# Constant products in TensorE's gaps during the first chunk's attention

## The chip, the cores and the metric

The kernel runs on one core of one Trainium2 chip. The metric is the device time of one launch in microseconds (us); lower is better. Three runs of the kernel before gave 825.18, 826.74 and 827.73 us, a median of 826.74 us. The profiled execution is a separate one and has its own time, given below.

## The reference

Three stages follow one another, on 2304 tokens of width 512 (4 sequences of 576 tokens, 8 heads of 64):

```
scores = scale * q @ k.T            # per sequence and head
scores = where(mask, scores, -1e9)  # heads 0-3: window of 32; heads 4-7: every 4th of 128
x = softmax(scores) @ v             # then heads side by side: x is 2304 x 512

h = x @ w_in                        # 512 -> 2048
x = (h * tanh(softplus(h))) @ w_out # 2048 -> 512

e = argmax(x @ w_gate); y = relu(x @ w1[e]) @ w2[e]   # 8 experts, 512 -> 1024 -> 512
out = softmax_weight(e) * sigmoid(x @ w_output_gate)[e] * y
```

Everything is float32. The large products are made as three single-pass products of a high and a low part of each operand (high x high, low x high, high x low).

## The kernel before

The tokens are worked in six chunks of 384. A chunk's attention consists of eight groups G of 96 queries, four heads and 128 keys each: four plain groups, then four of the dilated heads. For one group TensorE makes the scores (`scores`, line 373, into the PSUM tile `ps_s`), VectorE scales and masks them (`mask_scores`, 774) and finds the row maximum (779), ScalarE takes the exponentials with their sums (`probs_of`, 654 and 660), VectorE normalises (`normalise`, 785 and 787), TensorE transposes the result (`turn_probs`, 385, into `acc`), ScalarE copies it to SBUF (`copy_turned`, 667, tile `probsT`), TensorE multiplies by the values (`values`, 392), and VectorE splits the result into `xT_hi` and `xT_lo` (`split_x`, 807 and 809), which are the first product's operands.

In chunk 0 there is no other work to put between these steps. The order on TensorE is written out by hand: scores of groups 0 and 1, and then for G from 0 to 8: values of G-1, scores of G+2, transposes of G. (Group 8 is the first of the next chunk.) The score tile has one place, so scores of G+2 wait until VectorE has masked group G+1; masked scores have two places, so masking group G+2 waits until group G has been transposed. On VectorE the order of one pass is: mask and maximum of G+1, normalise G, split G-1. On ScalarE it is: exponentials of G, copy of the transposed G-1.

After that come six rounds, one per chunk, of sixteen steps: `gemm1` (line 408) makes a block of 128 hidden columns from `xT_hi`, `xT_lo` and the rounded `w_in` in twelve products, ScalarE and VectorE apply the activation in four and three instructions, GpSimd makes its low part `g_lo` (1094), and `gemm2` (423) adds the block's share of the second product in nine. The next chunk's attention is spread between these steps. The gate and the sending of tokens to the experts follow one chunk behind; then the experts run (lines 543 to 578). The first `gemm1` waits for the last `split_x` of chunk 0.

GpSimd's first work is to split five early weight blocks as they arrive (1087, 1089). The tile `g_hi` (three places of 128x384) is first written by the activation of the first round; `misc` and `ps_h` are PSUM banks, and `misc` also takes the exponentials of group 8, `ps_h` those of groups 0 to 7.

Of the kernel before, what the change touches and what calls it, by code (L numbers as in the profile page):

```python
# [5 lines left out]
F32 = mybir.dt.float32  # L6
# [14 lines left out]
P = 128  # L21
# [3 lines left out]
CHUNK = 384  # L25
# [4 lines left out]
NG = PLAIN + DIL  # L30
# [38 lines left out]
def steps_of(c):  # L69
    if c == NCHUNK - 1:  # L70
        return LAST_TURN_AT, LAST_LOGITS_AT, LAST_JOIN_AT, LAST_RANKS_AT
    return TURN_AT, LOGITS_AT, JOIN_AT, RANKS_AT
# [12 lines left out]
def build(nc, pack, masks, eye, tri, small, gates, sel, w_in, w_out, w1, w2, out):  # L85
# [5 lines left out]
    with ctx:  # L91
        def sem(name):
            return ctx.enter_context(nc.semaphore(name))

        def sb(name, shape, dt=F32, where=ctx):
            return where.enter_context(nc.sbuf_tensor(name, shape, dt))
# [18 lines left out]
        g_hi = sb("g_hi", [P, RING, CHUNK], F32R, phase1)  # L115
# [42 lines left out]
        ps_h = [ctx.enter_context(nc.psum_tensor(f"ps_h{i}", [P, 512], F32)) for i in range(2)]  # L158

        ps_s = ctx.enter_context(nc.psum_tensor("ps_s", [P, 2, 512], F32))  # L160
        misc = ctx.enter_context(nc.psum_tensor("misc", [P, 512], F32))
# [5 lines left out]
        consts_in = sem("consts_in")  # L167
        half_set = sem("half_set")
        zeroed = sem("zeroed")
        padded = sem("padded")  # L170
        w_raw = [sem(f"w_raw{i}") for i in range(2 * SET)]
        w_rounded = sem("w_rounded")
# [74 lines left out]
        def group_place(ring, weights, G):  # L247
            if AHEAD <= G < NG:
                at = (2 * SET - NG + G) * PIECE
                return weights[:, at:at + PIECE]  # L250
            return ring[:, G % AHEAD, :]

        def probs_place(G):
            return early_probs if G < NG and G % 2 else probs[:, :, :]
# [106 lines left out]
        def _(pe):  # L361
            def scores(G):
                qk = group_place(qkv, w_loaded, G)
                if AHEAD <= G < NG:
                    pe.wait_ge(early_in[G - AHEAD], 16)
                else:
                    pe.wait_ge(qkv_in[G % AHEAD], 16 if G < AHEAD else 16 * (G // AHEAD))
                if G > 0:
                    pe.wait_ge(masked, G)
                for pair in range(HG // 2):  # L370
                    for odd in range(2):
                        d = slice(odd * DH, (odd + 1) * DH)
                        mm = pe.matmul(ps_s[0:QP, odd, pair * P:(pair + 1) * P], qk[d, pair * QP:(pair + 1) * QP],  # L373
                                       qk[d, K_OFF + pair * P:K_OFF + (pair + 1) * P],
                                       start=True, stop=True, skip_group_check=True)
                mm.then_inc(scores_ready, 1)

            def turn_probs(G):
                pe.wait_ge(weights_ready, G + 1)
                if G > 0:  # L380
                    pe.wait_ge(probsT_copied, G)
                for h in range(HG):
                    at = T_OFF + h % 2 * QP
                    to = turned[:, h * QP:(h + 1) * QP] if G < NG else ps_s[:, h // 2, at:at + QP]
                    mm = pe.transpose(to, probs_place(G)[:, h, :], ident[0:QP, 0:QP])  # L385
                mm.then_inc(probsT_full, 1)
# [97 lines left out]
            def round_(c):  # L484
                turn_at, logits_at, join_at, ranks_at = steps_of(c)
                for st in range(NF):
# [24 lines left out]
                    if n >= LAG:  # L511
                        gemm2((n - LAG) // NF, (n - LAG) % NF)

            scores(0)
            scores(1)
            pe.wait_ge(ident_in, 16)
            for G in range(NG + 1):
                if G > 0:
                    if G > 2:
                        pe.wait_ge(xlo_done, G - 2)  # L520
                    values(G - 1, acc[(G - 1) % 2])
                if G + 2 <= NG:
                    scores(G + 2)
                if G < NG:
                    turn_probs(G)
            pe.wait_ge(consts_in, 16 * 4)
            for c in range(NCHUNK):
                round_(c)
# [546 lines left out]
        @block.gpsimd  # L1075
        def _(pool):
            def subtract_mlp(i):
                at = slice(W_ORDER[i] * PIECE, (W_ORDER[i] + 1) * PIECE)
                pool.wait_ge(w_rounded, i - W_EARLY + 1)
                nc.gpsimd.tensor_tensor(w_lo[:, at], w_loaded[:, at], w_hi[:, at].bitcast(F32),  # L1080
                                        ALU.subtract).then_inc(w_mlp_lo, 1)

            def split_early(i):

                at = slice(W_ORDER[i] * PIECE, (W_ORDER[i] + 1) * PIECE)
                pool.wait_ge(w_raw[i], 16)
                nc.gpsimd.tensor_copy(w_hi[:, at], w_loaded[:, at]).then_inc(early_rounded, 1)
                pool.wait_ge(early_rounded, i + 1)
                nc.gpsimd.tensor_tensor(w_lo[:, at], w_loaded[:, at], w_hi[:, at].bitcast(F32),
                                        ALU.subtract).then_inc(w_mlp_lo, 1)  # L1090

            def subtract_g(n):
                pool.wait_ge(g_hi_done, n + 1)
                nc.gpsimd.tensor_tensor(g_lo[:, n % RING, :], u_sb[:, n % RING, :], g_hi[:, n % RING, :].bitcast(F32),  # L1094
                                        ALU.subtract).then_inc(g_lo_done, 1)

            def dispatch(c):
                pool.wait_ge(pos_ready, c + 1)
                nc.gpsimd.sem_inc(turns, 1)
                for t in range(NT):  # L1100
                    nc.gpsimd.indirect_dma_start(out=xs, out_offset=bass.IndirectOffsetOnAxis(ap=pos_i[:, t:t + 1], axis=0),
                                                 in_=rows[:, t, :], in_offset=None).then_inc(dispatched, 16)

            def round_(c):
                for st in range(NF):
                    n = c * NF + st
                    G = NG * (c + 1) + st // 2
                    if n >= 1:
                        subtract_g(n - 1)
                    if c == 0 and W_EARLY + st < 2 * SET:  # L1110
                        subtract_mlp(W_EARLY + st)
                    if c > 0 and st == steps_of(c)[3] + 1:
                        dispatch(c - 1)

            for i in range(W_EARLY):
                split_early(i)
            for c in range(NCHUNK):
                round_(c)
            subtract_g(NCHUNK * NF - 1)

            def split_w1(e, pieces=range(KD)):
                for q in pieces:
                    at = bass.ds((e % 2) * SET * PIECE + q * PIECE, PIECE)
                    pool.wait_ge(w_hi_done, e * SET + q + 1)
                    nc.gpsimd.sem_inc(turns, 1)
                    nc.gpsimd.tensor_tensor(w_lo[:, at], stage[:, q, :], w_hi[:, at].bitcast(F32), ALU.subtract).then_inc(w1_lo, 1)  # L1126

            def write_tile(t):

                pool.wait_ge(y_ready, t + 2)  # L1130
                nc.gpsimd.sem_inc(turns, 1)
                nc.gpsimd.indirect_dma_start(out=out, out_offset=bass.IndirectOffsetOnAxis(ap=id_out[:, 0:1], axis=0),  # L1132
                                             in_=y_row[:, :], in_offset=None, bounds_check=N - 1,
                                             oob_is_err=False).then_inc(y_out, 16)
                pool.wait_ge(y_out, 16 * t + 16)
                nc.gpsimd.sem_inc(y_free, 1)

            def expert_tiles(e, more):
                tiles = pool.value_load(table[0:1, bass.ds(e, 1)], min_val=1, max_val=N // P)
                base = pool.value_load(table[0:1, bass.ds(e + NE, 1)], min_val=0, max_val=N // P + NE)  # L1140
                with pool.If(tiles > 1):
                    with pool.Fori(0, tiles - 1) as j:
                        write_tile(base + j)
                if more:
                    split_w1(e + 2)
                write_tile(base + tiles - 1)

            split_w1(0, range(KD - 1))
            dispatch(last)
            split_w1(0, [KD - 1])  # L1150
            split_w1(1)
            pool.wait_ge(table_ready, 1)
            with pool.Fori(0, NE - 2) as e:
                expert_tiles(e, True)
            with pool.Fori(NE - 2, NE) as e:
                expert_tiles(e, False)
# [77 lines left out]
```

## Time and profile before

| | us |
|---|---|
| median of three runs | 826.74 |
| profiled execution, whole | 827.01 |
| its span, first to last instruction | 825.2 |
| TensorE busy in the span | 784.5 (95%) |
| VectorE busy | 515.8 (63%) |
| ScalarE busy | 393.0 (48%) |
| GpSimd busy | 254.5 (31%) |

The whole of the profiled execution is 1.8 us longer than its span. Busy shares are averages over stages that are limited by different things; matmuls are pipelined, so that a busy TensorE need not be at its peak. The granted clock of TensorE is a share of its full speed: 1.00 is 2.4 GHz and 0.50 is 1.2 GHz.

### The profile page before, as it was taken

How to read it: one execution, taken by the hardware profiler on the slowest of the kernel's cores; microseconds unless marked ns; L12 is line 12 of the kernel's file. 1: busy time of each engine (PE TensorE's matmuls, PEld its weight loads, DVE VectorE, ACT ScalarE, POOL GpSimd, SP SyncE). 2: the span in 40 equal slices, each digit the busy share in tenths (PEclk: the TensorE clock that was granted, in tenths of full speed). 3: DMA queues.
4: the chain of work that ended last, by engine and by line, in shares of the span. 5: the costliest groups of instructions: out<-in, count | busy, mean ns of one | idle time of the engine just before them, and what ended most of it. 6: DMA issues, size and time to landing. Idle time of an engine off the chain costs nothing.

```text
span 825.2 us, 13119 instructions
## 1 busy us (share of the span) xinstructions
PE 784.5 (95%) x4432; PEld 661.8 (80%) x4433; DVE 515.8 (63%) x1089; ACT 393.0 (48%) x946; POOL 254.5 (31%) x193
## 2 busy tenths in 40 slices
PE   5799999999999999999999999759999999999995
PEld 4688888888888888888888989537888888888883
DVE  5666665567556765675566343457676767767752
ACT  5588666666666666556655555612212113113000
POOL 5466421113211311131113213433505054154100
PEclk9999999999999999999999999869999999999998
DMA  9931111112111211121101201248273546644110
GB/s 333 357 100 36 36 37 36 36 35 75 37 36 36 75 36 36 36 75 36 36 1 56 86 1 40 102 155 306 94 237 98 195 140 191 203 140 140 52 38 25
DMA packets 33633, 78.78 MB, mean 95 GB/s; under 512 B 3920, under 2 KB 4720, under 8 KB 33584
## 3 DMA queue, kind: packets, MB, share of 16 engines
q1 hardware_dynamic: 18096, 36.06, 14.1%
q10 hardware_dynamic: 12368, 31.82, 11.5%
q0 software_dynamic: 3120, 10.26, 3.2%
q8 instruction: 29, 0.48, 0.2%
q14 instruction: 20, 0.16, 0.1%
HBM read 65.75 MB, written 12.37 MB: 95 GB/s over the span
## 4 chain that ended last, share of the span: by engine, by line
PE 92%; DVE 2%; ACT 2%; issue 1%; DMA 1%; POOL 1%; DVEq 0%; POOLq 0%
PE acc L423 24%; PE ps_h L408 24%; PE ps_h L559 15%; PE acc L578 14%; PE ps_s L373 4%; PE misc L392 2%; PE acc L567 2%; PE ps_s L385 2%; PE misc L548 1%; PE misc L434 1%; PE acc L392 1%; PE acc L385 1%; PE misc L450 0%; DMA stage<-in_pack 0%; ACT probsT L667 0%
## 5 line engine op out<-in xcount | busy, mean ns | idle before, releaser
L1094 POOL TENSOR_TENSOR g_lo<-u_sb,g_hi 128x384 fp32r<-128x384 f32 x96 | 96.8, 1009 | 338.5 <-DVE g_hi L826 338.3
L408 PE MATMUL ps_h<-xT_hi,w_hi 128*128 128x384 f32 x384 | 133.7, 348 | 1.2 <-DVE xT_lo L809 1.2
L408 PE MATMUL ps_h<-xT_hi,w_lo 128*128 128x384 f32 x384 | 129.8, 338 | 0.0
L408 PE MATMUL ps_h<-xT_lo,w_hi 128*128 128x384 f32 x384 | 129.7, 338 | 0.0
L672 ACT ACTIVATE u_sb<-u_sb 128x384 f32<-128x384 f32 x96 | 50.3, 524 | 165.6 <-DVE u_sb L815 165.6
L423 PE MATMUL acc<-w_hi,g_hi 128*128 128x512 f32 x288 | 120.0, 417 | 0.9 <-POOL g_lo L1094 0.9
L423 PE MATMUL acc<-w_hi,g_lo 128*128 128x512 f32 x288 | 113.2, 393 | 0.0
L423 PE MATMUL acc<-w_lo,g_hi 128*128 128x512 f32 x288 | 113.1, 393 | 0.0
L815 DVE TENSOR_SCALAR u_sb<-ps_h 128x384 f32<-128x384 f32 x96 | 53.5, 558 | 92.0 <-PE ps_h L408 92.0
L1126 POOL TENSOR_TENSOR w_lo<-stage,w_hi 128x1024 f32 (+1 forms) x32 | 75.7, 2396 | 35.9 <-ACT w_hi L627 26.3
L627 ACT ACTIVATE w_hi<-stage 128x1024 f32 (+1 forms) x32 | 31.6, 1048 | 112.4 <-issue 92.7
L821 DVE SCALAR_TENSOR_TENSOR u_sb<-u_sb,ps_h 128x384 f32<-128x384 f32 x96 | 53.0, 552 | 45.0 <-ACT u_sb L678 44.2
L408 PEld LDWEIGHTS ps_h<-xT_hi,w_hi 128*128 128x128 f32 x384 | 72.8, 190 | 3.9 <-issue 1.5
L408 PEld LDWEIGHTS ps_h<-xT_lo,w_hi 128*128 128x128 f32 x384 | 72.9, 190 | 2.3
L408 PEld LDWEIGHTS ps_h<-xT_hi,w_lo 128*128 128x128 f32 x384 | 72.6, 189 | 0.0
L578 PE MATMUL acc<-w_hi,heT_hi 128*128 128x512 f32 x168 | 68.1, 405 | 1.9 <-DVE heT_lo L1020 1.9
L423 PEld LDWEIGHTS acc<-w_hi,g_hi 128*128 128x128 f32 x288 | 54.1, 188 | 19.1 <-issue 3.1
L1132 POOL DMA_INDIRECT out<-y_row,id_out x21 | 20.8, 991 | 155.3 <-DVE y_row L1028 154.3
L578 PE MATMUL acc<-w_hi,heT_lo 128*128 128x512 f32 x168 | 66.3, 394 | 0.0
L578 PE MATMUL acc<-w_lo,heT_hi 128*128 128x512 f32 x168 | 66.2, 394 | 0.0
L423 PEld LDWEIGHTS acc<-w_hi,g_lo 128*128 128x128 f32 x288 | 54.1, 188 | 12.0
L423 PEld LDWEIGHTS acc<-w_lo,g_hi 128*128 128x128 f32 x288 | 54.2, 188 | 8.3
(149 smaller groups left out, 1452.9 us busy)
## 6 DMA issues: line engine op xcount, KB each, us to landing
stage<-in_w ACTq DMA_DIRECT2D x32, 512.0 KB, 6.0
stage<-in_pack SPq DMA_DIRECT2D x43, 352.0 KB, 3.0
stage_w<-in_w ACTq DMA_DIRECT2D x28, 512.0 KB, 4.3
x_row<-dispatched_x SPq DMA_DIRECT2D x22, 258.0 KB, 2.7
w_loaded<-in_w_in SPq DMA_DIRECT2D x8, 512.0 KB, 7.8
w_loaded<-in_w_out SPq DMA_DIRECT2D x8, 512.0 KB, 7.8
dispatched_x<-x2T SPq DMA_DIRECT2D x8, 258.0 KB, 5.8
stage_w<-in_w SPq DMA_DIRECT2D x4, 512.0 KB, 5.3
```

The source lines that it names most:

```text
L373: mm = pe.matmul(ps_s[0:QP, odd, pair * P:(pair + 1) * P], qk[d, pair * QP:(pair + 1) * QP], qk[d, K_OFF + pair * P:K_OFF + (pair + 1) * P ...
L385: mm = pe.transpose(to, probs_place(G)[:, h, :], ident[0:QP, 0:QP])
L408: mm = pe.matmul(ps_h[f % 2][:, 0:CHUNK], w[:, o:o + P], x[:, c % 2, k, :], start=(k == 0 and w is w_hi and x is xT_hi), stop=(k == KD - 1 ...
L423: mm = pe.matmul(acc[t][:, :], g[:, n % RING, t * P:(t + 1) * P], w[:, o:o + D], start=(f == 0 and g is g_hi and w is w_hi), stop=(f == NF ...
L559: mm = pe.matmul(ps_h[half][:, :], x[:, k * P:(k + 1) * P], w[:, o:o + 512], start=(k == 0 and x is xe_hi and w is w_hi), stop=(k == KD - ...
L578: mm = pe.matmul(acc[0][:, :], x[:, k * P:(k + 1) * P], w[:, o:o + 512], start=(k == 0 and x is heT_hi and w is w_hi), stop=(k == FE // P ...
L627: nc.scalar.activation(w_hi[:, bass.ds((e % 2) * SET * PIECE + q * PIECE, PIECE)], stage[:, q, :], ACT.Copy).then_inc(w_hi_done, 1)
L672: nc.scalar.activation(u, u, ACT.Exp).then_inc(u_ready, 1)
L815: nc.vector.tensor_scalar(u_sb[:, n % RING, :], ps_h[n % 2][:, 0:CHUNK], H_MAX, None, ALU.min).then_inc(h_clamped, 1)
L821: nc.vector.scalar_tensor_tensor(out=u, in0=u, scalar=1.0, in1=ps_h[n % 2][:, 0:CHUNK], op0=ALU.subtract, op1=ALU.mult, reverse0=True).the ...
L1094: nc.gpsimd.tensor_tensor(g_lo[:, n % RING, :], u_sb[:, n % RING, :], g_hi[:, n % RING, :].bitcast(F32), ALU.subtract).then_inc(g_lo_done, 1)
L1126: nc.gpsimd.tensor_tensor(w_lo[:, at], stage[:, q, :], w_hi[:, at].bitcast(F32), ALU.subtract).then_inc(w1_lo, 1)
```

## The change

GpSimd, before its first split, sets the first place of `g_hi` to 1.0 (a new `memset` with a semaphore `filled`). TensorE waits for that and then issues products of this tile with itself, each 128x128 by 128x384 in the single-pass type, whose results nobody reads: 10 ahead of everything, 4 after the scores of group 0, 4 after the scores of group 1, and in each of the eight passes 4 ahead of the transposes and 3 behind them, and 6 after the last pass, ahead of the first `gemm1`. They write `misc`, or `ps_h` at the end. That is 10 + 4 + 4 + 8 x 7 + 6 = 80 products. Nothing is taken away.

```diff
+            def keep_busy(bank, count):
+
+                for _ in range(count):
+                    pe.matmul(bank[:, 0:CHUNK], g_hi[:, 0, 0:P], g_hi[:, 0, :], start=True, stop=True)
+
+            pe.wait_ge(filled, 1)
+            keep_busy(misc, 10)
             scores(0)
+            keep_busy(misc, 4)
             scores(1)
+            keep_busy(misc, 4)
             pe.wait_ge(ident_in, 16)
             for G in range(NG + 1):
                 if G > 0:
...
                 if G + 2 <= NG:
                     scores(G + 2)
                 if G < NG:
+                    keep_busy(misc, 4)
                     turn_probs(G)
+                    keep_busy(misc if G < NG - 1 else ps_h[0], 3)
+            keep_busy(ps_h[0], 6)
             pe.wait_ge(consts_in, 16 * 4)
...
+            nc.gpsimd.memset(g_hi[:, 0, :].bitcast(F32), 1.0).then_inc(filled, 1)
             for i in range(W_EARLY):
                 split_early(i)
```

The first piece is TensorE's program from its start to the values of group 0, before the change; line 373 makes scores, 385 transposes, 392 multiplies by the values.

```order
L360 UNCONDITIONAL_BRANCH
L373 MATMUL ps_s<-stage 96x128 x12
L385 MATMUL acc<-ident,probs 128x96 x4
L392 MATMUL acc<-probsT,stage 64x96 x4
L373 MATMUL ps_s<-stage 96x128 x4
L385 MATMUL acc<-ident,u_sb 128x96 x4
```

The same place in the changed kernel, where every line number is one higher and line 518 is the new product:

```order
L361 UNCONDITIONAL_BRANCH
L518 MATMUL misc<-g_hi 128x384 x10
L374 MATMUL ps_s<-stage 96x128 x4
L518 MATMUL misc<-g_hi 128x384 x4
L374 MATMUL ps_s<-stage 96x128 x4
L518 MATMUL misc<-g_hi 128x384 x4
L374 MATMUL ps_s<-stage 96x128 x4
L518 MATMUL misc<-g_hi 128x384 x4
L386 MATMUL acc<-ident,probs 128x96 x4
L518 MATMUL misc<-g_hi 128x384 x3
L393 MATMUL acc<-probsT,stage 64x96 x4
L374 MATMUL ps_s<-stage 96x128 x4
```

The scores, which stood in a row of twelve, are parted by fours of the new product, and each set of transposes has four of them ahead of it and three behind. The steps that were there keep their order. The second piece is the start of GpSimd's own work in the changed kernel, where the split of the first weight block (1100) came first before:

```order
L1088 UNCONDITIONAL_BRANCH
L1128 MEMSET g_hi 128x384
L1100 CAST w_hi<-w_loaded 128x1024
```

One instruction is put ahead of it; the rest of GpSimd's order is as it was.

## Rows read from the trace of the kernel before

**Rows 1.** The page: the span, and the clock over 40 equal slices of it.
```profile
span 825.2 us, 13119 instructions
PEclk9999999999999999999999999869999999999998
```
**Rows 2.** Timeline, TensorE, first `gemm1`: start, us, engine line op, tiles, count.
```profile
37.59 0.52 PE L408 MATMUL ps_h<-xT_lo,w_hi 128*128 128x384 f32 x1
...
40.79 0.52 PE L408 MATMUL ps_h<-xT_hi,w_lo 128*128 128x384 f32 x1
```
**Rows 3.** Stretches: busy us of each engine, then granted clock, DMA share, GB/s.
```profile
4.40:37.00 32.60, 24.13 (x168) 17.45 (x168) 24.83 (x50) 19.61 (x85) 16.71 (x10) 1.00 1.04 370
...
559.00:560.00 1.00, 1.00 (x4) 0.81 (x3) 0.96 (x3) 0.86 (x1) 1.00 (x2) 0.50 0.83 235
```
**Rows 4.** Timeline, TensorE, where the expert stage starts.
```profile
555.17 1.09 PE L567 MATMUL acc<-ident,he 128*128 128x128 f32 x8 [0.94 <-DVE he L1011]
557.45 2.01 PE L559 MATMUL ps_h<-w_hi,xe_hi 128*128 128x512 f32 x4 [1.19 <-issue]
...
560.96 1.09 PE L559 MATMUL ps_h<-w_hi,xe_lo 128*128 128x512 f32 x4
```
**Rows 5.** The chain that ended last, in order of time: start us, us, what.
```profile
9.25 1.66 ACT ps_h L654 x8
...
10.93 0.21 ACT sums_eps L660
...
11.56 0.91 PE acc L392 x8
...
19.42 1.10 PE ps_s L373 x8
20.53 0.84 PE acc L385 x4
...
21.39 0.50 ACT probsT L667
21.89 0.14 issue
...
32.59 0.93 PE acc L392 x8
...
37.13 4.19 PE ps_h L408 x12
...
51.39 2.15 PE ps_h L408 x12
53.54 0.49 PE misc L392 x8
54.03 0.61 PE ps_s L373 x8
...
61.10 0.33 PE ps_s L385 x4
```
**Rows 6.** Timeline, VectorE, two passes of the attention loop.
```profile
17.95 0.69 DVE L774 SCALAR_TENSOR_TENSOR probs<-ps_s,mask_sb 96x512 f32<-96x512 f32 x1 [0.56 <-PE acc L385]
18.66 0.68 DVE L779 TENSOR_REDUCE neg_max<-probs 96x4 f32<-96x512 f32 x1
...
20.45 0.36 DVE L809 TENSOR_TENSOR xT_lo<-acc,xT_hi 128x192 fp32r<-128x192 f32 x1
...
24.99 0.69 DVE L774 SCALAR_TENSOR_TENSOR probs<-ps_s,mask_sb 96x512 f32<-96x512 f32 x1 [0.66 <-PE acc L385]
...
27.63 0.50 DVE L809 TENSOR_TENSOR xT_lo<-acc,xT_hi 128x192 fp32r<-128x192 f32 x1
```
**Rows 7.** Timeline, TensorE, the opening; idle time before it in brackets.
```profile
4.37 1.17 PE L373 MATMUL ps_s<-stage 64*96 64x128 f32 x8 [4.37 <-DMA stage<-in_pack]
6.53 1.17 PE L373 MATMUL ps_s<-stage 64*96 64x128 f32 x8 [0.99 <-DVE probs L774]
```
**Rows 8.** Timeline, GpSimd, its first weight block.
```profile
9.93 1.04 POOL L1087 CAST w_hi<-w_loaded 128x1024 fp32r<-128x1024 f32 x1 [9.45 <-DMA w_loaded<-in_w_in]
```

More of the change, by code:

```diff
@@ L169, in build @@
         zeroed = sem("zeroed")
+        filled = sem("filled")
         padded = sem("padded")
```

## The prediction

> **What bounds the kernel now.** I read the page, then the pace of TensorE's products, then the stretches with their clock, then the chain of waits, then VectorE's and TensorE's timelines in the first 40 us. The page shows a span of 825.2 us and a TensorE clock near full in every slice but two [rows 1]; the record of the stretch 4.40 to 37.00 says 1.00 as well [rows 3]. The pace says otherwise. In the first `gemm1`, ten products of 384 columns go by between 37.59 and 40.79 us [rows 2]: 0.32 us each. Later twelve of the same take 2.15 us, some 0.175 us each with the lead-in taken off, and the first twelve take 4.19 [rows 5]. 384 columns in 0.32 us is the lower level, 1.2 GHz. So the 1.00 at the start is a lack of records, not a measured clock. Where the record has a 0.50, at 559 us, four products of 512 columns take 1.9 to 2.0 us against 1.09 at the full clock behind it [rows 3, 4], the same ratio. The reader is to see that the chip runs the whole first attention, and the first `gemm1`, at half speed.
>
> The other products of the attention show the same two speeds. In the opening the values take 0.91, the scores 1.10, the transposes 0.84 us; in the rounds 0.49, 0.61 and 0.33 [rows 5].
>
> What orders the attention is read off the chain. One pass runs values, scores, transposes, ScalarE's copy and the way back: 0.92 + 1.10 + 0.84 + 0.50 + 0.14 + 0.02 = 3.52. From the values of group 0 at 11.56 to those of group 6 at 32.59 there are six passes [rows 5]: 21.03 / 6 = 3.505 us, the same. TensorE at half clock is thus the bound here, while VectorE waits 0.56 to 0.66 us a pass for it [rows 6]. Every microsecond of this stage is on the path: nothing but attention can run, and the first `gemm1` starts when it is done.
>
> **The change part by part.**
> *The clock.* A rise is what the change can bring. Before the low stretch at 557 TensorE had made only transposes and had waited 0.94 and 1.19 us [rows 4]; it came back to full after some 3.5 us of dense 128x128 products (557.45 to 560.96). In the first attention TensorE was busy 24.13 of 32.60 us and did not rise [rows 3]; those are small or transposing products. The new ones are of the dense kind. Ten of them at 0.32 are 3.2 us, followed by scores (1.17) and four more (1.28) with no wait between. I take it that the clock rises in this opening and stays up, since in each pass seven dense products lie between the others, and no stretch without them is longer than values and scores, 1.1 us, beside the waits.
>
> *The opening.* The memset is not in the trace. GpSimd's copy of 1024 columns takes 1.04 us [rows 8], so 384 columns take some 0.4 us as an estimate; if it starts 0.9 us into the span, an estimate too, TensorE can begin at 1.3 and the ten end at 4.5, against 4.37 when the scores' data lands [rows 7]. That delays scores(0) by 0.1 to 0.2 us; a memset that takes the whole 1.04 us would make it 0.8. Nothing waits for GpSimd: its first split starts at 9.93 after 9.45 us of waiting for data [rows 8]. The fours behind scores(0) cost 1.28 us at the low clock where TensorE waited 0.99 [rows 7], 0.70 at the high one. Then ScalarE takes over: values(0) at 11.56 follow the exponentials of group 1 (1.66), which do not depend on TensorE's speed any more [rows 5]. Value taken: 0.1 us late, ends -0.3 (scores faster) and +0.8.
>
> *The six passes.* At the full clock three loops compete.
> (a) TensorE and ScalarE: 0.49 + 0.61 + four products (4 x 0.175 = 0.70) + 0.33 + copy 0.50 + 0.16 = 2.79. The three products behind the transposes (0.53) lie under the copy (0.66 with its hand-overs), as long as the clock is high.
> (b) VectorE's own work in a pass: from the mask at 17.95 to the end of the split at 20.81 is 2.86, with a hand-over 2.9; in the dilated groups, where the split writes with a stride, 24.99 to 28.13 is 3.14 [rows 6].
> (c) A loop over two passes, because masking G+2 waits for the transposes of G: values 0.49, scores 0.61, four products 0.70, transposes 0.33, mask 0.69, maximum 0.68, exponentials 1.66, sums 0.21, copy 0.50, and hand-overs 0.22 = 6.09, or 3.05 a pass [rows 5, 6].
> VectorE and loop (c) are nearly level. I take 3.1: six passes save 6 x (3.505 - 3.1) = 2.4 us. With 2.9 it is 3.6, with 3.3 (both loops in each other's way) 1.2. Values(6) themselves save 0.93 - 0.49 = 0.44. Behind them the stage ends on VectorE (split, mask of group 8, split: 33.52 to 37.13 in the chain, 3.6 us [rows 5]), which the change leaves alone; the six products ahead of `gemm1` (1.05) lie under it.
>
> *The first `gemm1`.* It takes 2.15 instead of 4.19 us: 2.04 saved. It is on the path: the activation of its block follows at once, and the chain goes on through it.
>
> *Given back.* Eighty products at 0.175 are 14 us of TensorE, all in waits of the stage but the fours in loop (c). Behind the first `gemm1`s everything is released by the same work, so the whole is shifted forward; loads of weights are well ahead of their use.
>
> Sum: +0.1 - 2.4 - 0.44 - 2.04 = -4.8 us. From the profiled execution's 827.01 that is 822.2; the median of the runs shown is 0.27 lower, so 822.0 us, 0.57% faster.
>
> A rule speaks against the transposes' share. The transposes take 0.84 us in the opening and 0.33 in a round [rows 5], so they follow the clock like the rest. The Trainium skill, TensorE: Matmul & The Clock Gate, Part 4 (PE-mode transpose), says that the full clock does not engage for transposes, since they do not count as busy work in the same way. Were that to hold for their speed, loop (c) would lose half of 0.51 us, a pass would take 3.31, and the sum would be 823.2; the row of 0.33 decides against it. That they count for little would also agree with the fall at 557 behind a stretch of transposes.
>
> **The rivals.**
> 1. *The clock stays low through the attention; slower.* For it: 24.13 us of work in 32.60 did not raise it [rows 3], and the new products are under half of a pass. Against it: they are just the kind that raised it elsewhere, 3.2 us of them come in one piece, and TensorE hardly waits in the opening. Price: a pass becomes 0.92 + 1.10 + 1.28 + 0.84 + 0.96 (three products, now longer than the copy's 0.66) = 5.10, so 1.59 more in each of seven, 11.1; some 1.9 in the opening, where three fours of 1.28 stand in waits of 0.3 to 1.0, and 0.7 at the end, where six take 1.92 against 1.2 us of wait: 13.7 in all, less about 1 as `gemm1` then meets a warmer engine. 839 to 840 us. It decides from the point where more than some 40% of the passes are run low (1.59 lost in each against 0.4 won in the others and 2.5 behind them).
> 2. *The clock rises and falls in turns.* Half of the seven passes at 1.59 more, half at 0.4 less: +4.2, and the first `gemm1` -2.04: about +2, 829 us. For it: the products stand in bursts between waits. Against: the rounds, which mix attention products with dense ones, keep full pace after the rise.
> 3. *The attention keeps its pace, only `gemm1` gains.* If the fours hold up the transposes, and with them the masks, by as much as the faster products give, or the rise comes only late, 2.04 remains: 824.8, or 0.25% faster. For it: VectorE's slack is only 0.4 to 0.66 us a pass [rows 6]. Against: the two-pass loop counts the fours and is still 0.45 shorter.
> 4. *All is faster than I take it*: VectorE alone bounds (2.9) and the opening gains 0.3: 820.4.
>
> **How the numbers follow.** The forecast, with rival 4 as its lower end, gets 0.70 (its own range 820.0 to 824.0), rival 3 gets 0.13, rival 2 0.09 and rival 1 0.08. A measurement of this kernel can tell about 0.3%, or 2.5 us, from no change: below 824.3 is faster, above 829.2 slower. So faster gets 0.70 (a little of the forecast's tail goes to no change, a little of rival 3's comes back), within 0.3% 0.16 (rival 3 and part of rival 2), slower 0.14 (rival 1 and the rest of 2). The range runs from 819.5, the lower end with the shown runs' scatter of about 1 us, to 828.0, which takes in rival 3 and leaves out 1 and most of 2.
>
> **What would show it.** In the changed profile: the new products' spacing, 0.32 at first and 0.175 from about 5 to 8 us on; scores at 0.61 and transposes at 0.33 already in the first attention; passes of 3.0 to 3.2 us instead of 3.5; TensorE's waits for ScalarE's copy and VectorE's normalised rows shrunk, and VectorE without its 0.6 us a pass; the first `gemm1` at about 34.4 instead of 37.1 us and 2.15 long; from there on the same waits, some 4.8 us earlier. Wrong would be a spacing of 0.32 still at 20 us (rival 1), runs of either spacing (rival 2), or passes of 3.5 us with short scores (rival 3). A gain that is there at 50 us and gone at the end would break the step "shifted forward".

## The result and the profile after

The changed kernel took 821.19 us in the median of four runs (820.65 to 821.53), against 827.23 us for the kernel before (825.18 to 827.73). The ratio is 0.9929, with a 95% interval from 0.9912 to 0.9946: faster, as forecast, and 0.8 us below the forecast's 822.0. A second set of runs, told below, gave a smaller ratio, 0.9946 (0.9928 to 0.9964). Both hold the forecast of 0.9943; what stands behind the difference between them the prediction did not see.

The profiled execution took 821.43 us, with a span of 819.6 us. First TensorE's timeline in the opening of the changed kernel (start us, us, engine line op, tiles, count; idle time before it in brackets). Line 518 is the constant product, 374 the scores, 386 the transposes, 393 the values:

```profile
1.24 3.57 PE L518 MATMUL misc<-g_hi 128*128 128x384 f32 x10 [1.24 <-POOL g_hi L1128]
4.73 1.17 PE L374 MATMUL ps_s<-stage 64*96 64x128 f32 x8
5.83 1.21 PE L518 MATMUL misc<-g_hi 128*128 128x384 f32 x4
6.97 0.68 PE L374 MATMUL ps_s<-stage 64*96 64x128 f32 x8
```

The first scores take 1.17 us as before [rows 7], the second 0.68. The clock rose among the four products between them, some 6 us into the span, and from there to the first `gemm1` every set of scores takes 0.68. The scores start at 4.73 instead of 4.37.

Then the chain that ended last, in order of time (start us, us, what), which answers to [rows 5]:

```profile
14.85 0.56 PE acc L393 x8
15.40 0.61 PE ps_s L374 x8
16.02 0.89 PE misc L518 x4
16.91 0.35 PE acc L386 x4
...
17.35 0.70 DVE probs L787
...
18.07 0.69 DVE neg_max L792
...
19.09 1.36 ACT ps_h L667 x7
...
20.59 0.47 ACT probsT L680
...
21.20 0.56 PE acc L393 x8
...
24.42 0.68 DVE neg_max L792
...
25.91 0.43 DVE xT_hi L820
...
26.88 0.70 DVE u_sb L787
...
30.72 0.56 PE acc L393 x8
31.28 0.90 PE misc L518 x4
...
33.74 1.25 PE ps_h L518 x6
34.98 2.33 PE ps_h L409 x12
...
47.38 2.11 PE ps_h L409 x12
```

From 14.85 to 21.20 this is the loop over two passes that the prediction called (c): values, scores, the four constant products, transposes, mask, maximum, exponentials, copy, and values again two passes on: 21.20 - 14.85 = 6.35 us, or 3.18 a pass. Before, it was the one-pass loop of 3.52 us with nothing but half-speed products and the copy. Once, in the dilated groups, the chain goes through VectorE's own pass, the prediction's (b): maximum, normalising, split and the next mask, at 26.88, follow one another there without a wait for TensorE. Scores and transposes stand at 0.61 and 0.35 now. The fours are on the path, as the prediction had it, but at 0.89, not 0.70. The first `gemm1` starts at 34.98 instead of 37.13 and takes 2.33 instead of 4.19. The chain's next `gemm1` starts at 47.38, before at 51.39 [rows 5]: 4.0 us earlier.

To see what becomes of these 4 us, here is the same place much later: the first transposes of the last chunk's rows, in the kernel before, and then in the changed one.

```profile
525.05 0.60 PE L434 MATMUL misc<-ident,rows 128*128 128x128 f32 x4
```

```profile
520.97 0.60 PE L435 MATMUL misc<-ident,rows 128*128 128x128 f32 x4
```

4.08 us are still there. But the span is shorter by 5.6 us, so 1.5 us come from behind that place. The timeline of the changed kernel at the start of the expert stage, which answers to [rows 4]:

```profile
542.48 2.05 PE L572 MATMUL ps_h<-w_hi,xe_hi 128*128 128x512 f32 x4 [0.88 <-DVE xe_hi L1016]
...
551.15 1.09 PE L580 MATMUL acc<-ident,he 128*128 128x128 f32 x8 [0.95 <-DVE he L1024]
553.39 1.18 PE L572 MATMUL ps_h<-w_hi,xe_hi 128*128 128x512 f32 x4 [1.14 <-issue]
...
556.28 1.09 PE L572 MATMUL ps_h<-w_hi,xe_hi 128*128 128x512 f32 x4
```

Where the kernel before ran four products in 2.01 us after these transposes and waits, this execution runs them in 1.18. The stage begins at the low clock in both (2.04 us for its first four products before, 2.05 here), but its second low stretch, at 557 in the kernel before, is missing. Whether that is the change's doing was the first question for the experiments.

### The profile page after: what moved, and what is told of

It is laid out like the page before. It is cut to its first block, busy times and chain, and to the rows that moved or that the text cites. A ratio compares the mean times of both kernels' runs of the same rounds, so it can differ in the third digit from the quotient of the medians.

```text
span 819.6 us, 13280 instructions
## 1 busy us (share of the span) xinstructions
PE 788.0 (96%) x4512; PEld 666.0 (81%) x4513; DVE 516.1 (63%) x1089; ACT 392.3 (48%) x946; POOL 255.0 (31%) x194
## 4 chain that ended last, share of the span: by engine, by line
PE 92%; DVE 3%; ACT 2%; issue 1%; DMA 1%; POOL 1%; DVEq 0%; POOLq 0%; ACTq 0%
PE acc L424 25%; PE ps_h L409 24%; PE ps_h L572 15%; PE acc L591 14%; PE ps_s L374 3%; PE misc L393 2%; PE acc L580 2%; PE ps_s L386 2%; PE misc L561 1%; PE misc L435 1%; PE misc L518 1%; ACT ps_h L667 1%; PE misc L451 0%; DVE neg_max L792 0%; DMA dispatched_x<-rows,pos_i 0%
```

## The experiments

**The changed kernel once more.** No edit.

> The changed kernel once more, in more runs. Its first profile is 5.6 us shorter than that of the kernel before, but only 4.0 to 4.1 us of that stand at 47 and at 521 us; the rest comes in the expert stage, where the kernel before shows a second low stretch of the clock at 557 and the changed one none. Theory (that low stretch comes and goes from run to run and has nothing to do with the change): some runs near 821 at a mean clock of 0.985 to 0.987, others near 822.5 to 823 at 0.981 to 0.983, as the kernel before has some at 825 (0.985) and some at 827 (0.983). Rival (the change takes that low stretch away): all runs at 0.985 or above, 820.5 to 821.6.

Measured: 822.68 us in the median of six runs (820.51 to 823.50), 826.94 for the kernel before in twelve; ratio 0.9946 (0.9928 to 0.9964). The runs fall into two heaps in both kernels. Before: four from 824.23 to 825.22, with mean clocks of 0.985 to 0.987, and eight from 826.84 to 827.44, all at 0.983. Changed: two at 820.5 (0.987) and four from 822.60 to 823.50 (three at 0.982, one at 0.985). The profile of this run is one of the upper heap:

```profile
551.13 1.09 PE L580 MATMUL acc<-ident,he 128*128 128x128 f32 x8 [0.95 <-DVE he L1024]
553.36 2.07 PE L572 MATMUL ps_h<-w_hi,xe_hi 128*128 128x512 f32 x4 [1.14 <-issue]
...
557.81 1.10 PE L572 MATMUL ps_h<-w_hi,xe_hi 128*128 128x512 f32 x4
```

The same program, the same transposes and the same wait, and now the low stretch is there. So it comes and goes by itself, and the rival is refuted. In the traces it is worth 1.5 us (the fourth four of this tile starts at 557.81 instead of 556.28). The heaps lie 2.3 and 2.4 us apart, and the first profile's 821.43 lies between them; what makes up the rest no profile shows. Heap against heap the change is worth 824.83 - 820.53 = 4.3 us in the lower and 827.12 - 822.96 = 4.2 us in the upper (means).

**Only the opening.** Everything behind the first 18 products is taken out:

```diff
-                    keep_busy(misc, 4)
                     turn_probs(G)
-                    keep_busy(misc if G < NG - 1 else ps_h[0], 3)
-            keep_busy(ps_h[0], 6)
```

> Only the 10 + 4 + 4 products of the opening are kept; none in the eight passes and none ahead of the first gemm1. Theory (dense products must go on to hold the clock, the attention's own products do not): the clock rises at 5 to 8 us as in the changed kernel, falls again within some us of the last four, the later passes take 3.5 us and the first gemm1 starts at 36.5 to 37.5 us and takes 3.2 to 4.2; 825 to 828 us. Rival A (the attention's products hold the clock once it is up): passes of 2.9 to 3.1 us, gemm1 at 33.5 to 34.5, 820 to 821.5 us. Rival B (the gain is not the clock's but that of the opening): about 821 with passes of 3.5 us.

Measured: 825.05 us (824.09 to 826.61, 11 runs), ratio 0.9984 (0.9973 to 0.9995). Two stretches of its span (busy us of each engine, then granted clock, DMA share, GB/s), and TensorE's timeline:

```profile
11.00:14.00 3.00, 1.72 (x20) 1.20 (x20) 2.76 (x6) 2.22 (x12) 2.91 (x3) 0.99 1.04 411
14.00:17.00 3.00, 2.15 (x17) 1.65 (x18) 2.76 (x6) 2.30 (x12) 2.92 (x2) 0.50 1.05 388
```

```profile
7.91 0.97 PE L518 MATMUL misc<-g_hi 128*128 128x384 f32 x4
...
12.33 0.68 PE L374 MATMUL ps_s<-stage 64*96 64x128 f32 x8
...
15.69 1.17 PE L374 MATMUL ps_s<-w_loaded 64*96 64x128 f32 x8
...
36.99 0.66 PE L409 MATMUL ps_h<-xT_hi,w_hi 128*128 128x384 f32 x1 [1.21 <-DVE xT_lo L819]
```

The clock rises, and falls back at about 14 us, some 5 us after the last of the constant products (7.91 + 0.97 = 8.88), with only attention products and waits in between; from there on passes take 3.52 us and the first `gemm1` starts at 36.99, against 37.13. Rivals A and B fall. This is also the first record of the low clock during the first attention: here the clock had been up, so its fall is written down as 0.50, at the very pace for which the kernel before shows 1.00 [rows 3]. The reading of that 1.00 as a missing record is thereby shown. Most of the 1.8 us in the median is not the opening's: at 525 us this kernel is 0.17 us ahead, and 9 of its 11 runs are of the lower heap, against 8 of 17 of the kernel before. Heap against heap 0.6 us remain, of which the trace shows the 0.17.

**Only the loop.** The 10, 4 and 4 products ahead of group 0 are taken out, the rest stays.

> The opening's 18 products are left out, the seven of each pass and the last six are kept. Theory (dense products raise the clock also when they are in bursts of three and four between attention products): some passes of 5.1 us at the low clock at first, then the rise, then passes of 3.2; 822 to 826 us by how many are low. Rival (the piece of ten is what raises it; sevens in a pass are too few): all eight passes near 5.1 us, first gemm1 at 47 to 49 us, 836 to 840 us.

Measured: 822.93 us (821.95 to 824.34, 5 runs), ratio 0.9958 (0.9943 to 0.9972).

```profile
9.65 1.65 PE L518 MATMUL misc<-g_hi 128*128 128x384 f32 x4
11.10 0.84 PE L386 MATMUL acc<-ident,probs 96*128 96x96 f32 x4
11.64 1.31 PE L518 MATMUL misc<-g_hi 128*128 128x384 f32 x3
12.88 0.87 PE L393 MATMUL acc<-probsT,stage 128*64 128x96 f32 x8
13.68 0.68 PE L374 MATMUL ps_s<-stage 64*96 64x128 f32 x8
```

One four and one three at the low pace, and the scores at 13.68 are already at 0.68. The prediction's first rival, bursts that are too short and lie on the path at half speed through the whole stage, is far off: it would have needed some eight such passes, and there was one. The price of missing the opening is 1.5 us (first `gemm1` at 36.51 against 34.98).

**Without the fours.** Only `keep_busy(misc, 4)` ahead of the transposes is taken out of the loop; three products a pass remain.

> The four products ahead of each set of transposes are left out; the opening, the three behind the transposes and the last six are kept. Theory (the fours stand in the loop over two passes, the three do not, and three dense products a pass hold the clock): passes fall from 3.18 to 2.9 in the plain and 3.14 us in the dilated groups, where VectorE has no wait left; first gemm1 0.5 to 1.5 us earlier; 819.5 to 820.7 us. Rival (three a pass are too few): the clock falls back, passes of 3.5 us or more and a first gemm1 of 4.2; 824 to 827 us.

Measured: 821.88 us (819.58 to 823.18, 6 runs), ratio 0.9935 (0.9918 to 0.9952). The median missed the expected 819.5 to 820.7, because only two of the six runs are in the lower heap (819.6, at 0.985). What the run was to tell apart stands in the timeline:

```profile
22.12 0.55 PE L386 MATMUL acc<-ident,probs 96*128 96x96 f32 x4 [0.17 <-DVE probs L799]
...
23.71 0.56 PE L393 MATMUL acc<-probsT,w_loaded 128*64 128x96 f32 x8 [0.49 <-ACT probsT L679]
...
33.84 0.41 PE L409 MATMUL ps_h<-xT_hi,w_hi 128*128 128x384 f32 x1 [0.63 <-DVE xT_lo L821]
```

TensorE now waits for VectorE (0.17) and ScalarE (0.49) in a pass, where in the changed kernel it had no gap but 0.2 us for the copy; the clock holds all the same. The pass falls to 2.9 us in the plain groups, which is VectorE's own work [rows 6], and 3.0 in the mean over the six (values at 11.68 and 29.70). The first `gemm1` starts 1.1 us earlier, and at 520 us 1.0 of it is still there. The fours cost that much and were not needed. This is read from the traces: in the ratios (0.9935 against 0.9929 and 0.9946) the two kernels can't be told apart.

**Narrow products.** The same places and instructions, but three products of 16 columns for each of 384:

```diff
-                for _ in range(count):
-                    pe.matmul(bank[:, 0:CHUNK], g_hi[:, 0, 0:P], g_hi[:, 0, :], start=True, stop=True)
+                for _ in range(3 * count):
+                    pe.matmul(bank[:, 0:16], g_hi[:, 0, 0:P], g_hi[:, 0, 0:16], start=True, stop=True)
```

> Each of the 80 products is replaced by three of 16 columns instead of one of 384: TensorE is as little idle as before, but streams 48 columns where it streamed 384. Theory (it is the columns streamed that raise the clock, not that the engine has something to do): the clock stays low as it did in the kernel before, and the products lie on the path, a pass of 3.7 to 5.2 us; 828 to 840 us. Rival (not being idle is enough): rise at 5 to 8 us, passes near 3.2, 820 to 823 us.

Measured: 865.10 us (862.34 to 866.57, 5 runs), ratio 1.0453 (1.0436 to 1.0470). A stretch of its span, and its timeline:

```profile
15.00:58.00 43.00, 43.00 (x248) 39.88 (x248) 16.70 (x34) 14.24 (x62) 11.66 (x7) 1.00 0.52 169
```

```profile
1.24 6.57 PE L518 MATMUL misc<-g_hi 128*128 128x16 f32 x30 [1.24 <-POOL g_hi L1128]
...
22.39 1.17 PE L374 MATMUL ps_s<-stage 64*96 64x128 f32 x8
...
77.79 0.52 PE L409 MATMUL ps_h<-xT_hi,w_lo 128*128 128x384 f32 x1
78.11 0.47 PE L409 MATMUL ps_h<-xT_hi,w_hi 128*128 128x384 f32 x1
78.42 0.34 PE L409 MATMUL ps_h<-xT_lo,w_hi 128*128 128x384 f32 x1
```

TensorE is busy in 43.00 of 43.00 us, its weight loads in 39.88, and the scores still take 1.17. (The 1.00 is again a stretch without a record.) The clock rises only in the first `gemm1`, at 78 us. So a TensorE without idle time, loading weights most of it, was not followed by a rise here; in this run, as in the changed kernel, open_only, no_fours and best, the rise came among products of 384 columns, and in loop_only just behind a three of them. Narrow and wide products differ in more than one thing (columns, their number, the share of weight loads), and which of them matters no run takes apart. The Trainium skill, TensorE: Matmul & The Clock Gate, "What's actually happening", says that the gate is set by how busy the engine has been lately; this trace does not agree if busy is read from the profile's busy column, whose 43.00 of 43.00 us went with the low level. The size was missed by far: 30 such products take 6.57 us, 0.22 each, so a four cost 2.7 us and a pass 7.1, against the 3.7 to 5.2 expected.

**The late gaps.** The second place where the clock is low is the start of the expert stage. Constant products were put there too (a tile `busy` of its own, since `g_hi` is overwritten by then; the bank `ps_s` is free). The lines that make and fill the tile are left out here:

```diff
             pe.wait_ge(counts_read, 1)
+            keep_busy(ps_s[:, 0, :], 32)
             transpose_x(0)
+            keep_busy(ps_s[:, 0, :], 4)
             pe.wait_ge(w1_lo, KD)
             first_product(0, 0)
             transpose_x(1)
+            keep_busy(ps_s[:, 0, :], 5)
             transpose_hidden(0)
+            keep_busy(ps_s[:, 0, :], 5)
```

> The changed kernel with the same constant products also where the expert stage starts: 32 in the wait for the first expert's rows, 4 behind their transposes, 5 and 5 in the two waits before the second tile (the constant tile has a place of its own, since the old one is reused there). Theory (the first expert products run low because of that wait, and the second low stretch comes of the transposes and waits before the second tile): the first twelve-by-two products run at 1.09 us per four from the start, no low stretch at 553 to 561, 1.6 us less than the changed kernel's profile and 1.6 to 3 less than its mean; 818.6 to 819.8 us, with little scatter. Rival (TensorE's rows there wait for loads, so a faster clock is not seen, or the products delay the transposes): 821 to 823 us.

Measured: 818.98 us (818.85 to 820.96, 4 runs), ratio 0.9918 (0.9897 to 0.9938).

> The kernel before with only the late products of the run named late, none in the first attention. Theory (the two places are independent): 826.85 less 1.6 to 3 us, 823.8 to 825.3, with little scatter; attention passes of 3.5 us and a first gemm1 of 4.2 as in the kernel before. Rival (late products cost as much as they give): 826 to 828 us.

Measured: 823.06 us (822.89 to 823.40, 6 runs), ratio 0.9960 (0.9946 to 0.9973). This is the kernel before with the late products alone, and it gained 3.8 us instead of the expected 1.6 to 3. The timeline of the run named late:

```profile
531.25 7.86 PE L519 MATMUL ps_s<-busy 128*128 128x384 f32 x32 [0.24 <-DVE cnt L1000]
539.77 0.66 PE L562 MATMUL misc<-ident,x_row 128*128 128x128 f32 x4 [0.67 <-DMA x_row<-dispatched_x]
...
541.30 1.17 PE L573 MATMUL ps_h<-w_hi,xe_hi 128*128 128x512 f32 x4 [0.18 <-DVE xe_hi L1021]
...
550.84 1.19 PE L573 MATMUL ps_h<-w_hi,xe_hi 128*128 128x512 f32 x4 [0.34 <-issue]
```

The 32 products fill the wait for the first expert's rows and still leave 0.67 us of it. The first expert products run at 1.17 us per four from the start (2.05 in the changed kernel), and the second low stretch is gone. The median against the changed kernel of the same set of runs is 3.7 us shorter. The six runs of late_only lie within 0.5 us, all at a mean clock of 0.991, where the kernel before has its two heaps: the scatter came from this place. (Of the four runs of late three are within 0.2 us, and one is 2 us above, at 0.989; what was low in that one no profile shows.) With that scatter nearly gone on both sides, the early products alone are worth 823.06 - 818.98 = 4.08 us, as in the traces (4.0 at 47 us, 4.08 at 521).

**Both, trimmed.** The run named late, without the fours and with 8 products in the opening instead of 10.

> The run named late without the fours ahead of the transposes, and with 8 instead of 10 products in the opening. Theory (fours lengthen the pass by 0.2 us; the opening's last two delay the first scores by 0.36): first scores at 4.4, first gemm1 at 33.4 to 33.9 us against 34.98, and the late gain of late: 817.3 to 818.8 us. Rival (eight products are too few for the rise in the opening, or three a pass do not hold the clock in every run): passes of 3.5 us for a while, 819 to 822 us.

Measured: 817.36 us (816.89 to 817.85, 4 runs), ratio 0.9890 (0.9872 to 0.9909), the fastest of all.

```profile
1.24 2.93 PE L519 MATMUL misc<-busy 128*128 128x384 f32 x8 [1.24 <-POOL busy L1132]
4.37 1.17 PE L375 MATMUL ps_s<-stage 64*96 64x128 f32 x8 [0.21 <-DMA stage<-in_pack]
...
33.47 0.41 PE L410 MATMUL ps_h<-xT_hi,w_hi 128*128 128x384 f32 x1 [0.61 <-DVE xT_lo L826]
```

The scores start when their data lands, eight products were enough for the rise in this trace, and the first `gemm1` starts 1.5 us before the changed kernel's.

## Why the prediction was right, and where its sizes were off

- *The clock, not the work, is what is won.* Right. It rose in the opening at about 6 us and stayed up with the sevens (in open_only, without them, it fell; the threes alone were enough in no_fours). In the kernel before the whole first attention ran at the low level.
- *The opening, 0.1 us late.* Right: the values of group 0 start at 11.66, before at 11.56 [rows 5]. The scores were 0.36 late, not 0.1 to 0.2, but ScalarE's exponentials took over, as it said.
- *Six passes at 3.1.* Measured (30.72 - 11.66) / 6 = 3.18, so 2.0 us instead of 2.4. Loop (c) bounds the plain groups and VectorE's own pass (b) the dilated ones, nearly level, as the prediction had them. The mis-sized term of (c) is the four products: 0.89 us on the path, counted to the end of the last of them, and not 4 x 0.175 = 0.70. The values count 0.56 in it, and not 0.49.
- *From the values of group 6 to `gemm1`.* 4.24 us (30.72 to 34.96) instead of 4.54: 0.30 saved, not 0.44, for these values too take 0.56. VectorE's first and last instruction of the stretch in the changed kernel:

```profile
31.32 0.50 DVE L820 CAST xT_hi<-acc 128x192 fp32r<-128x192 f32 x1 [0.19 <-PE acc L393]
...
34.31 0.51 DVE L822 TENSOR_TENSOR xT_lo<-acc,xT_hi 128x192 fp32r<-128x192 f32 x1
```

It works from 31.32 to 34.82 without a wait, and `gemm1` starts 0.14 later, so the stage still ends on VectorE, as the prediction had it. The six products end at the same time (33.74 + 1.25 = 34.99), which is why the chain shown above runs over TensorE. Without the fours they end earlier and `gemm1` visibly waits for VectorE (0.63 us).
- *The first `gemm1`, 2.04.* Measured 4.19 - 2.33 = 1.86. The prediction's 2.15 ends where TensorE's next piece starts (51.39 + 2.15 = 53.54 [rows 5]), while the 4.19 ends with the last product, as the 2.33 does.
- *Shifted forward.* Right to 521 us: 4.08 us. The sum of the early part is thus 4.0 to 4.1 where the prediction had 4.8.
- *What was not in it:* the low stretch at 557, which the prediction took from one trace, is there in some runs and not in others. The first profile of the changed kernel had none of it, and the clocks of its first four runs (0.985 to 0.987) fit that, while three of the four of the kernel before lie in or near the upper heap. So the difference came out at 6 us instead of 4. That the forecast's 822.0 lies within 0.8 us of the measured time is in part luck: a gain forecast too large by 0.7 to 0.8 met runs that were faster for another reason.

Of the rivals, the low clock (1) and the turns (2) did not occur. (The about 1 us that rival 1 takes off for a warmer `gemm1` rests on no row; in narrow, with the attention low throughout, the first `gemm1` took 3.85 us, 0.3 less than before.) Nor did an attention that keeps its pace while `gemm1` gains (3): passes fell to 3.18, and in open_only, where they stay at 3.52, the first `gemm1` is at the low level too. The fours, which that rival named, cost 1 us and not all of the gain. The transposes at 0.33 to 0.35 in the first attention show that they follow the clock, against the reading of the Trainium skill (TensorE: Matmul & The Clock Gate, Part 4) that was weighed.

## What to carry to other kernels

Read TensorE's clock from the spacing of equal products, and take a granted clock of 1.00 ahead of the first recorded change for no record at all. Where a stage of small products is bound by TensorE at half clock, a few wide products in its waits can pay for themselves, but only those that lie under another engine's work are free: take each burst out by itself and look at the chain. Before a gain of half a per cent is put down to a change, look whether both kernels' runs fall into heaps, and compare heap with heap or remove what makes them.

## What was not expected of the hardware

- A product of 16 columns with its weight load took 0.22 us at the low clock (30 in 6.57 us), against 0.32 for one of 384 columns: a 24th of the columns took two thirds of the time. And TensorE shown busy for 43 of 43 us stayed at the low level.
- One burst of four and one of three wide products between attention products (9.65 to 13.68 us in loop_only) were followed by the rise; a piece of ten was not needed.
- The same program loses or keeps 1.5 us from one execution to the next by whether the clock falls in a stretch of transposes and two waits of about 1 us.
